# One table function for each gate, eight tile slots, earlier tile loads and earlier splits of the first weights in a fused attention and two-layer MLP kernel

## The diff under test

Both gates become one ScalarE activation done in place: SiLU on the gate tile in layer one, after which VectorE makes one product where it made two, and the sigmoid-approximated GELU on the tile in layer two, which leaves VectorE no product there. The sigmoid's ring `sg_ring` goes; layer two uses eight tile slots where it had four, layer one keeps four slots for the products and gets four for the gates. Input operands are split four operands ahead in layer one and six ahead in layer two, where it was three. The first tiles of each second product are loaded at unit 5 and unit 22, where it was unit 16 and unit 28. The weights of layer one's second product come in three loads instead of one, the last two of their twelve blocks lie elsewhere, and the first weights of layer two are loaded at unit 15 and split without waiting for the end of the second product. Four of the seven first weight splits of layer one move into the last three attention pairs on ScalarE and the last two on GpSimd, both of which run one turn fewer of their loops for it.

```diff
-        g_ring = at("g_ring", 195584, [P, 2, HB])
-        sg_ring = at("sg_ring", 195584, [P, 4, HB])
-        v_ring = at("v_ring", 201728, [P, 4, HB])
+        g_ring = at("g_ring", 195584, [P, 4, HB])
+        v_ring = at("v_ring", 195584, [P, 8, HB])
-        wm_end = at("wm_end", 138240, [P, 2, 2, DM], F32R)
+        wm_10 = at("wm_10", 189440, [P, 2, DM], F32R)
+        wm_11 = at("wm_11", 195584, [P, 2, DM], F32R)
...
+        def v_slot(i):
+
+            return 4 + i % 4 if i < 4 * N1 else (i - 4 * N1) % 8
...
# SyncE
+                if n == 5:
                     sp.wait_ge(x_lo, 3 * OPS)
                     for m in range(HS_RING):
                         load_hid(m)
...
-                    if q == 2 and n == 28:
+                    if q == 2 and n == 22:
                         sp.wait_ge(x_lo, 6 * OPS)
                         for m in range(B1_TILES, B1_TILES + HS_RING):
                             load_hid(m)
...
# VectorE
             def finish_tile(n, q):
-                if n < N1:
-                    i = tile(n, q, 0)
-                    dve.wait_ge(sig_done, i + 1)
-                    nc.vector.tensor_tensor(sg_ring[:, 2 + i % 2], g_ring[:, i % 2],
-                                            sg_ring[:, 2 + i % 2], ALU.mult).then_inc(gated, 1)
-                    dve.wait_ge(gated, i + 1)
-                    nc.vector.tensor_tensor(v_ring[:, i % 4], v_ring[:, i % 4],
-                                            sg_ring[:, 2 + i % 2], ALU.mult).then_inc(hid_made, 1)
-                    return
-                for r in range(2):
-                    i = tile(n, q, r)
-                    dve.wait_ge(sig_done, i + 1)
-                    nc.vector.tensor_tensor(v_ring[:, i % 4], v_ring[:, i % 4], sg_ring[:, i % 4],
-                                            ALU.mult).then_inc(hid_made, 1)
+                i = tile(n, q, 0)
+                dve.wait_ge(act_done, i + 1)
+                dve.wait_ge(c_made, 8 * n + 2 * q + 2)
+                nc.vector.tensor_tensor(v_ring[:, v_slot(i)], v_ring[:, v_slot(i)],
+                                        g_ring[:, i % 4], ALU.mult).then_inc(hid_made, 1)
+
+            LEAD = {1: 4, 2: 6}
...
# ScalarE
-                    nc.scalar.activation(sg_ring[:, 2 + i % 2], g_ring[:, i % 2], ACT.Sigmoid,
-                                         scale=1.0).then_inc(sig_done, 1)
+                    nc.scalar.activation(g, g, ACT.Silu).then_inc(act_done, 1)
...
-                    nc.scalar.activation(sg_ring[:, i % 4], v_ring[:, i % 4], ACT.Sigmoid,
-                                         scale=1.702).then_inc(sig_done, 1)
+                    nc.scalar.activation(h, h, ACT.Gelu_apprx_sigmoid).then_inc(act_done, 1)
...
# ScalarE and VectorE, beside the combining (the VectorE form)
-                    e = x_turn(n)
-                    if e % 3 < 2 and k >= 4:
-                        x_lo_op(e + 1, k - 4)
-                    if e != 3 and k + 3 < OPS:
-                        x_lo_op(e, k + 3)
+                    e, lead = x_turn(n), LEAD[place(n)[0]]
+                    if e != 3 and k + lead < OPS:
+                        x_lo_op(e, k + lead)
+                    if e % 3 < 2 and k + lead >= OPS:
+                        x_lo_op(e + 1, k + lead - OPS)
...
# ScalarE, attention
-            with act.Fori(0, PAIRS // 2 - 1) as i:
+            with act.Fori(0, PAIRS // 2 - 2) as i:
                 pair(2 * i + 1, 1)
                 pair(2 * i + 2, 0)
+            pair(PAIRS - 3, 1, early=(0, 1))
+            pair(PAIRS - 2, 0, early=(2, 3))
             pair(PAIRS - 1, 1, final=True)
...
# GpSimd, attention
+            pair(PAIRS - 3, 1)
+            pair(PAIRS - 2, 0, early=(0, 1))
+            pair(PAIRS - 1, 1, final=True, early=(2, 3))
```

More of the change, by code:

```diff
@@ L208, in build @@
         c_made = sem("c_made")
-        sig_done = sem("sig_done")
-        gated = sem("gated")
+        act_done = sem("act_done")
         hid_made = sem("hid_made")
-        hid_stored = [sem(f"hid_stored{i}") for i in range(4)]
-        wm_in = sem("wm_in")
+        hid_stored = [sem(f"hid_stored{i}") for i in range(8)]
+        wm_in = [sem(f"wm_in{i}") for i in range(3)]
         wm_hi = sem("wm_hi")
@@ L259, in tile_row @@
             return (hid1 if stage == 1 else hid2)[f], HB * (2 * g + TILE_T[q])
+        def v_slot(i):
+            return 4 + i % 4 if i < 4 * N1 else (i - 4 * N1) % 8
         def stored(i):
-            return hid_stored[i % 4], 16 * (i // 4 + 1)
+            slot = v_slot(i)
+            if i < 4 * N1:
+                return hid_stored[slot], 16 * (i // 4 + 1)
+            return hid_stored[slot], 16 * ((N1 if slot >= 4 else 0) + (i - 4 * N1) // 8 + 1)
         def tile_of(m):
@@ L312, in wm_place @@
         def wm_place(t):
-            return wm_main[:, t] if t < 10 else wm_end[:, 11 - t]
+            return wm_main[:, t] if t < 10 else wm_10[:] if t == 10 else wm_11[:]
         def wo_place(t):
@@ L427, in store_hid @@
                 dst, token = tile_row(n, q, r)
-                sp.wait_ge(hid_made, i + 1)
-                sp.dma_start(dst[:, token:token + HB], v_ring[:, i % 4]).then_inc(stored(i)[0], 16)
+                if n < N1:
+                    sp.wait_ge(hid_made, i + 1)
+                else:
+                    sp.wait_ge(act_done, i + 1)
+                sp.dma_start(dst[:, token:token + HB], v_ring[:, v_slot(i)]
+                             ).then_inc(stored(i)[0], 16)
             def store_unit(n, q):
@@ L468, in _ @@
                         load_hid(m)
+                if n == 15:
+                    sp.wait_ge(mm_done, 14 * 16)
+                    for i in range(3):
+                        sp.dma_start(wm_raw[:, 4 * i:4 * i + 4],
+                                     w_mid[4 * P * i:4 * P * (i + 1)].rearrange(
+                                         "(f p) n -> p f n", p=P)).then_inc(wm_in[i], 16)
+                    load_w(NJ1)
             for m in range(HS_RING, B1_TILES):
@@ L1004, in c_place @@
                 if n < N1 and r == 0:
-                    return g_ring[:, i % 2]
+                    return g_ring[:, i % 4]
                 done, count = stored(i)
@@ L1008, in c_place @@
                     dve.wait_ge(done, count - 16)
-                return v_ring[:, i % 4]
+                return v_ring[:, v_slot(i)]
             def bank(at_bank, r):
@@ L1072, in combine @@
                 besides(n, 0)
-                if n not in (0, N1):
+                if 0 < n < N1:
                     finish_tile(n - 1, 3)
@@ L1077, in combine @@
                 c_11(n, 1)
-                finish_tile(n, 0)
                 besides(n, 2)
+                if n < N1:
+                    finish_tile(n, 0)
                 besides(n, 3)
@@ L1086, in combine @@
                 c_21(n, 1)
-                finish_tile(n, 1)
+                if n < N1:
+                    finish_tile(n, 1)
                 besides(n, 6)
@@ L1090, in combine @@
                 c_12(n, 1)
-                finish_tile(n, 2)
-                if n in (N1 - 1, N - 1):
+                if n < N1:
+                    finish_tile(n, 2)
+                if n == N1 - 1:
                     finish_tile(n, 3)
@@ L1122, in _ @@
             t_op(3)
+            x_lo_op(0, 3)
             dve.wait_ge(o_done, PAIRS)
@@ L1193, in exp_unit, with w_hi_op, pair @@
                                      accum_out=rowsum[:, 0, u:u + 1]).then_inc(exped, 1)
-            def pair(m, par, first=False, final=False):
+            def w_hi_op(J, n):
+                act.wait_ge(w_staged, 32 * (J + 1))
+                if W_MADE_NEEDED[n]:
+                    act.wait_ge(w_made, 4 * J + W_MADE_NEEDED[n])
+                if J and n:
+                    act.wait_ge(mm_done, 14 * (3 * J - 1) + 2 * n)
+                elif J > 1:
+                    act.wait_ge(mm_done, 14 * (3 * J - 3))
+                nc.scalar.copy(wop[:, (OPS * J + n) % 8, 0], w_source(n)).then_inc(w_hi, 1)
+            def pair(m, par, first=False, final=False, early=()):
                 n, old = m - 1, 1 - par
@@ L1206, in pair @@
                 exp_unit(m, par, 0)
+                for n_w in early:
+                    w_hi_op(0, n_w)
                 if not final:
@@ L1275, in wm_hi_op @@
             def wm_hi_op(t):
-                act.wait_ge(wm_in, 16)
-                act.wait_ge(mm_done, 14 * (N1 - 1) if t < 10 else 14 * N1 if t == 10 else
-                            14 * N1 - 2)
+                act.wait_ge(wm_in[t // 4], 16)
+                if t < 10:
+                    act.wait_ge(mm_done, 14 * (N1 - 1))
+                elif t == 10:
+                    act.wait_ge(c_made, 8 * N1)
+                else:
+                    act.wait_ge(hid_made, 4 * N1)
                 nc.scalar.copy(wm_place(t)[:, 0], wm_raw[:, t]).then_inc(wm_hi, 1)
@@ L1317, in take_u3, with activate @@
                 take(n, 4, r, s1u3)
-            def sigmoid(n, q):
+            def activate(n, q):
```

(78 more changed lines are left out.)

## What the kernel has to compute

```python
# attention with a compressive memory: B, H, S, D = 4, 8, 576, 64
scores = where(causal, -1e9, (q @ k.T) / sqrt(D))
a = exp(scores - scores.max(-1)); a /= a.sum(-1) + 1e-9
local = a @ v
q_p = phi(q)                                    # phi(x) = elu(x) + 1
mem_out = (q_p @ M_prev) / (q_p @ z_prev + 1e-6)
x = g * mem_out + (1 - g) * local               # g = sigmoid(beta); x becomes 2304 x 512
# layer one: w_gate, w_val 512 x 1536, w_out 1536 x 512
g = x @ w_gate
x = (g * (1 / (1 + exp(-g))) * (x @ w_val)) @ w_out
# layer two: w_in 512 x 2048, w_out 2048 x 512
h = x @ w_in
out = (h * (1 / (1 + exp(-1.702 * h)))) @ w_out
```

## Where the time went without the edit

| what | value |
|---|---|
| measured time, median of 3 | 1144.85 us |
| time of the profiled execution | 1144.76 us |
| span of the profile | 1142.9 us |
| busy PE (TensorE matmul) | 1070.4 us, 94% |
| busy DVE (VectorE) | 704.4 us, 62% |
| busy ACT (ScalarE) | 559.3 us, 49% |
| busy POOL (GpSimd) | 408.9 us, 36% |

### Profiler output for the unedited kernel

The page is one execution under the profiler, slowest core; times in us unless marked ns, Lnnn a source line. Parts: engine busy times, 40 slices in busy tenths (PEclk is TensorE's granted clock), DMA queues, the critical chain, the costliest instruction groups (busy, mean ns, idle before and its releaser), DMA issues.

```text
span 1142.9 us, 19099 instructions
## 1 busy us (share of the span) xinstructions
PE 1070.4 (94%) x6136; PEld 980.8 (86%) x6136; DVE 704.4 (62%) x1491; ACT 559.3 (49%) x1265; POOL 408.9 (36%) x399
## 2 busy tenths in 40 slices
PE   5999999998879999999989999987999979999998
PEld 3788888887769999999989999977999977888886
DVE  6799999998897666666562433278566563222221
ACT  4677778777544434434433334255455542333332
POOL 4665667566664315313252300226153231000000
PEclk9999999999998999999989999998999989999999
DMA  6222212210112122121633333122443354444442
GB/s 159 46 53 64 63 43 54 64 44 1 52 40 80 55 93 87 56 92 57 230 95 93 96 88 93 54 81 97 157 148 111 134 170 140 125 125 124 125 125 68
DMA packets 125908, 105.24 MB, mean 92 GB/s; under 512 B 66576, under 2 KB 119824, under 8 KB 125712
## 3 DMA queue, kind: packets, MB, share of 16 engines
q1 hardware_dynamic: 123248, 99.65, 29.1%
q10 hardware_dynamic: 2592, 4.72, 1.2%
HBM read 66.59 MB, written 37.75 MB: 91 GB/s over the span
## 4 chain that ended last, share of the span: by engine, by line
PE 73%; DVE 8%; issue 7%; ACT 7%; DMA 3%; POOL 2%; SPq 0%; DVEq 0%; ACTq 0%; POOLq 0%
PE psum L529 23%; PE psum L531 22%; PE psum L530 22%; ACT prob L1192 3%; PE psum L564 2%; PE psum L504 2%; PE psum L592 2%; DMA hid<-v_ring 2%; DVE v_ring L1056 1%; DVE xop L992 1%; DVE sg_ring L1047 1%; ACT pT_h L1168 1%; ACT xop L1273 1%; ACT qlast_h L1154 1%; DMA wo_raw<-in_moe_w_out_dram 1%
## 5 line engine op out<-in xcount | busy, mean ns | idle before, releaser
L529 PE MATMUL psum<-xop,wop 128*128 128x384 f32 x840 | 287.1, 342 | 39.4 <-ACT u L1303 14.5
L531 PE MATMUL psum<-xop,wop 128*128 128x384 f32 x840 | 284.4, 339 | 0.0
L530 PE MATMUL psum<-xop,wop 128*128 128x384 f32 x840 | 284.3, 338 | 0.0
L998 DVE TENSOR_TENSOR hh<-hs,hh 128x384 fp32r<-128x384 f32 x168 | 107.3, 648 | 208.6 <-ACT hh L1297 208.6
L529 PEld LDWEIGHTS psum<-xop,wop 128*128 128x128 f32 x840 | 160.4, 191 | 46.8 <-issue 22.0
L1297 ACT CAST hh<-hs 128x384 fp32r<-128x384 f32 x168 | 86.2, 513 | 227.1 <-PE psum L531 209.5
L530 PEld LDWEIGHTS psum<-xop,wop 128*128 128x128 f32 x840 | 160.7, 191 | 0.0
L531 PEld LDWEIGHTS psum<-xop,wop 128*128 128x128 f32 x840 | 160.4, 191 | 0.0
L1544 POOL TENSOR_TENSOR wop<-wst,wop 128x512 fp32r<-128x512 f32 x50 | 68.8, 1386 | 198.2 <-ACT wop L1255 197.7
L529 PE MATMUL psum<-wo,hh 128*128 128x512 f32 x288 | 113.0, 392 | 2.4 <-DVE hh L998 2.4
L531 PE MATMUL psum<-wo,hh 128*128 128x512 f32 x288 | 112.5, 391 | 0.0
(11 more groups left out here) (153 smaller groups left out, 2172.9 us busy)
## 6 DMA issues: line engine op xcount, KB each, us to landing
hid<-v_ring SPq DMA_DIRECT2D x168, 192.0 KB, 1.9
hs<-hid SPq DMA_DIRECT2D x168, 192.0 KB, 2.4
out_dram<-yo ACTq DMA_DIRECT2D x18, 256.0 KB, 3.1
q_in<-in_q_dram SPq DMA_DIRECT2D x32, 128.0 KB, 2.4
k_in<-in_k_dram SPq DMA_DIRECT2D x32, 128.0 KB, 2.5
v_in<-in_v_dram SPq DMA_DIRECT2D x32, 128.0 KB, 2.3
wst<-in_moe_w_in_dram SPq DMA_DIRECT2D x8, 512.0 KB, 4.7
wo_raw<-in_moe_w_out_dram SPq DMA_DIRECT2D x16, 256.0 KB, 4.7
```

The source lines that it names most:

```text
L529: nc.tensor.matmul(dst, ah, bh, start=start, stop=False, skip_group_check=True)
L530: nc.tensor.matmul(dst, ah, bl, start=False, stop=False, skip_group_check=True)
L531: return nc.tensor.matmul(dst, al, bh, start=False, stop=stop, skip_group_check=True)
L998: nc.vector.tensor_tensor(hh[:, slot, 1], hs[:, slot], hh[:, slot, 0], ALU.subtract).then_inc(hh_lo, 1)
```

## Expected

TensorE was taken to bound the kernel, its idle time left to win. Gains summed to 34.5 us; less 3 us in attention and about 1 for a table load, net about 30: 1115 us, range 1104 to 1130.

## Measured

Change in run time: -2.3%.

The changed kernel takes 1117.59 us (median of four, 1117.06 to 1120.84); the kernel before took 1145.03 us beside it. The ratio is 0.977, 95% interval 0.9747 to 0.9792: 27.4 us faster. The spans of the two profiled executions, 1142.9 and 1115.3 us, differ by 27.6 us.

What follows compares the result with a forecast made beforehand.

Steps and rivals of the forecast that it cites:

- the long middle of layer one: Middle of layer one: VectorE has slack there, so nothing is won.
- The first units of layer one: 284 to 362 us: VectorE, busy 69 of 78 us, sets the pace; 12 multiplications go, 9 us less and 1.5 of clock.
- Eight slots: Layer two: eight tile slots take the store waits away, 2 us before 895 us, and 6 with 1 of clock after.
- The start of layer two: 739 to 791 us: VectorE loses 15 of 41 us, GpSimd then limits, inputs split six ahead: 9 us and 2 of clock.
- The end of layer one's first product: 570 to 600 us: the last tile's finish is on the chain; one product fewer gives about 3 us and 1 of clock.
- The cost in attention: Last attention pairs: four weight splits on busy ScalarE and GpSimd may delay the probabilities by 3 us in all.
- The second table load: A second table load costs about 1 us.
- The clock as a whole: Clock gains of 1.5 us in 284 to 362, 1 at 570 to 600, 2 in 739 to 791, 1 after 895.

## Looking back

### Why the forecast of the time held, and which of its terms did not

**The main cause.** The gain is the VectorE product per tile that the one-instruction gates remove. With the gates alone changed the kernel took 1115.69 us against 1143.39, 27.7 us less; with one VectorE pass per tile added back to that kernel, ahead of the store, it took 1142.69 us against 1144.2. The kernel with the other parts (earlier loads, longer leads, early weight splits) and without the new gates and the eight slots took 1140.43 us against 1143.39, and on top of the gates these parts added nothing. As forecast, the long middle of layer one, where VectorE has slack, gained nothing (203.4 and 203.8 us). The forecast of 1115 us (1104 to 1130) named VectorE's work as the main thing and met 1117.59.

**How the product cost time.** In two ways of about the same size. With the added pass beside the chain, so that VectorE is as busy but no store waits for the pass, the kernel took 1127.56 us. So VectorE's time itself is near half of the gain, and it is paid mostly in the first units of each layer (4.3 and 5.1 us in units 0 to 2 and 18 to 20; a unit is one block of a layer's first product, 0 to 17 in layer one and 18 to 29 in layer two). The other half is that each tile ends later, and so its store. Between the pass beside the chain and the pass ahead of the store, one trace each, it shows in three places (and 2.0 us in units 18 to 20 that nothing here accounts for). At the end of layer one's first product (5.0 us) the second product waits for the last tile: from the end of the last combining to the issue of the last store it took 4.2 us with the pass ahead of the store, 2.7 with it beside and 1.0 with the gates alone. In units 21 to 28 (3.8 us) VectorE, about to combine a new tile into a slot, waits for that slot's store; of the 23.4 us of such waits before, none are left. At the last unit of layer two (6.6 us) the late stores hold up SyncE's ordered list, in which the loads of the second product's weights stand behind them: TensorE waited 5.4 us at once there before, 6.1 with the pass ahead of the store and 1.3 with it beside. The forecast had VectorE's time; it had the later end of a tile for the last tile of layer one alone, and put the waits for stores down to the number of slots.

**The first units of layer one, forecast at 10.5 us, gave 5.1** (units 0 to 2: 64.2 to 59.1 us; 59.8 with the gates alone). The step that failed is that VectorE, busy 69 of 78 us, sets the pace, so that its saved time counts in full. In units 0 to 2 it was busy 57.6 us before and 46.0 after, 11.6 less, and TensorE's idle time fell by 5.1 (14.7 to 9.6). Over half of what VectorE saved it stood waiting for ScalarE's half of the same splits: 5.4 us before, 12.8 after.

```profile
DVE xop L992 <- ACT xop L1273: 5.4, 6, 1.7
...
DVE xop L1004 <- ACT xop L1284: 12.8, 8, 2.1
```

ScalarE in turn waited 23.7 us for VectorE's combinings there, and GpSimd 17.5 us for the split operands, so a saving on one engine shortens the round by less. No run shortened the work of ScalarE alone, so that part is read from the waits and not shown by a run. The clock worked against it: between 284 and 362 us it was granted at 0.91 after and 0.96 before, where the forecast had counted on 1.5 us from it. The chain of waits of the kernel after shows matmuls at half rate right behind a wait, and then at full rate (start, us, what):

```profile
308.15 0.48 DVE g_ring L1037
308.63 0.14 issue
308.77 0.66 PE psum L541
309.43 0.32 PE psum L542
...
314.90 0.17 PE psum L542
```

A piece of 0.32 us is a matmul at the lower of the two levels, 1.2 GHz; 0.17 is the same matmul at 2.4 GHz. TensorE had stood idle for 3.2 us, waiting for VectorE, until 308.8 us, and stayed at the lower level until 314.5. By "TensorE: Matmul & The Clock Gate" of the Trainium skill (Part 1, the HAM clock gate), the clock falls to 1.2 GHz when the engine idles and comes back to 2.4 GHz when it works; this trace agrees.

**Eight slots, forecast at 9 us after unit 21 with the clock, gave nothing.** Units 21 to 28 did become 6.8 us shorter, and the rest of layer two 4.1. But with four slots the changed kernel took 1115.08 us, and with the gates alone, which has four, those eight units took 116.0 us against 116.5. The step that failed read a wait for a store as a lack of slots. The stores were late because the tiles were, and what the late tiles cost in the last stretch lay mostly at unit 29, behind late weight loads. That the forecast named about the right number of microseconds from unit 21 on (9, against 10.9) is luck.

**The start of layer two, forecast at 11 us, gave 8.3.** The forecast took GpSimd's sums and weight splits as the limit once VectorE is relieved, and gave a share to the inputs split six operands ahead, so that those sums begin earlier. That step failed: in the chain of waits of these three units GpSimd had 10.4 us before, none in the kernel after and 1.8 with the gates alone, while ScalarE's share rose from 5.8 to 16.4 us. With a lead of three the stretch was 1.6 us longer (55.2 to 53.6) and the whole kernel, 1115.91 us, no slower; the gates alone gave 6.8 of the 8.3.

**The end of layer one's first product, forecast at 4 us, gave 6.9**: TensorE's granted clock rose from 0.83 to 1.00 in 570 to 600 us, and its idle time fell from 5.1 to 2.0. The gates alone gave 6.2 of it. The early loads and splits, without the gates, gave 4.1; the two overlap.

**The cost in attention, forecast at 3 us**, is not shown to be there: unit 0 began at 294.9 us against 291.8. In three variants that keep the early splits it began at 292.5 to 293.2, in the kernel before and three variants of it without them at 291.1 to 292.5, so the two groups meet, with means about 1.5 us apart. The traces do not show whether ScalarE or GpSimd would cause it, and no run moved the early splits alone.

**The second table load**, forecast at about 1 us, came, and its 1283 ns cost nothing that shows: the kernel after has three loads, the kernel before two, and after the new one, at the start of layer two, ScalarE still waited 0.19 us for VectorE's tile. By "ScalarE activation tables: per-element evaluation and per-set limits" of the Trainium skill, functions of different sets lie one load of 1283 ns apart, and the function doesn't change what the instruction costs. The trace agrees with both: 526 and 524 ns for the new functions, 526 and 525 for the sigmoid.

**The clock as a whole**, forecast at 5.5 us, gave less. In the four stretches of clock time that the forecast had looked at, busy time times missing clock went from 13.9 to 7.9 us: 570 to 600 us gave 4.2 (forecast 1), 739 to 791 gave 2.8 and 895 to 960 gave 2.5, but 284 to 362 lost 3.6. In attention, up to unit 0, the granted clock fell from 0.99 to 0.98. Over the whole kernel it was 0.984 and 0.985, so about 2 us are left (an estimate, as is each of these sums). TensorE's idle time fell by 17.4 us, where the forecast's sum had 25 net: 20.7 less after attention, 3.3 more in it. Of the 10.2 us that its busy time lost, most are then not the clock: in units 21 to 28, granted 1.00 in both kernels, the busy time fell from 119.0 to 116.5 us, about 1 us of it because the second stretch holds six matmuls fewer. Short waits between matmuls, which busy time hides, are the likely rest; this is argued and not shown. That the total came out within 3 us owes something to luck: the first units of both layers were set 8 us too high, the end of layer one 3 too low, and the 11 us from unit 21 on came from the gates and not from the slots.

### What to carry to other kernels

An engine that is 60% busy over a kernel can still cost the bounding engine time in two ways: in stretches where its list is full, and by ending each piece of work later than it must. The later end can strike where nobody looks for it: a late store held up weight loads behind it in the same ordered list, and TensorE stood still for 5.4 us. Add a pass of the same size on the chain, then beside it, and the two come apart. A wait for a buffer's store may mean too few buffers or a late producer; finish the work earlier first, and see whether more buffers still buy anything. And take what the clock gives back from the granted clock of both kernels over the whole span, as a shorter stretch can run at a lower clock: here units 0 to 2 went from 0.95 to 0.88 while their time fell by 5.1 us.

### What the runs showed of the hardware that was not expected

How much longer a VectorE pass takes beside GpSimd. The products of layer one, all of one shape, ranged from 541 to 2201 ns in the kernel after, with a median of 553. In the timeline of the start of layer one, two GpSimd passes, which end at 303.48 and 306.01 us, run through the time in which VectorE's take 2.13 and 2.19 us; the next VectorE pass, of the first one's shape and alone, takes 0.94 (VectorE first, then GpSimd):

```profile
302.17 2.13 DVE L1004 TENSOR_TENSOR xop<-x,xop 128x768 fp32r<-128x768 f32 x1 [1.61 <-ACT xop L1284]
304.23 2.19 DVE L1059 TENSOR_TENSOR v_ring<-v_ring,g_ring 128x384 f32<-128x384 f32 x1
306.34 0.94 DVE L1004 TENSOR_TENSOR xop<-x,xop 128x768 fp32r<-128x768 f32 x1
```

```profile
301.63 1.85 POOL L1583 TENSOR_TENSOR t_b<-x,t_a 128x768 f32<-128x768 f32 x1
303.44 2.57 POOL L1585 TENSOR_TENSOR t_c<-x 128x768 f32<-128x768 f32 x1
```

Passes with one input in PSUM do not stretch: the 60 combinings of one line, 42 of them into `v_ring`, stayed between 540 and 558 ns, though 26 of them ran beside a GpSimd instruction for at least half their time.

```profile
L1030 DVE TENSOR_TENSOR v_ring<-psum,s1u x42: 540/557/558, 300.0 to 899.0; 128x384 f32<-128x384 f32 x42
```

By "GPSIMD Engine Reference" of the Trainium skill (section 1, Specifications), GpSimd shares its SBUF interfaces with VectorE, with contention where VectorE has two SBUF inputs; by "SBUF — State Buffer" (Terms), the loser blocks for the other's full instruction. These rows agree with both: each of the two long VectorE passes ends 0.8 and 0.4 us behind the GpSimd pass beside it, about the time it would take alone. A product moved from VectorE into ScalarE's function thus also saves the time it would have stood waiting for GpSimd: the 96 products of layer two in the kernel before had a median of 552 ns and a mean of 753 ns. Of these, the 72 that overlap no GpSimd instruction took at most 560 ns, and the 24 that do had a mean of 1358 ns.
